# First feed-forward: its first product as Strassen over pairs of token blocks, with streamed weights

### Which function is being tuned?

```python
# q, k, v: 8 batches x 8 heads x 576 tokens x 64, float32
def attention(q, k, v):
    k_p = k.reshape(B, H, 72, 8, D).mean(axis=3)
    v_p = v.reshape(B, H, 72, 8, D).mean(axis=3)
    scores = q @ k_p.T / sqrt(D)
    scores = scores - max(scores, axis=-1)
    attn = exp(scores)
    attn = attn / (sum(attn, axis=-1) + 1e-09)
    return attn @ v_p

x = attention(q, k, v)                  # as 4608 tokens x 512
h = x @ moe_w_in                        # 512 x 2048: the "first product"
g = maximum(0.01 * h, h)
y = g @ moe_w_out                       # 2048 x 512
a, b = y @ moe2_w1, y @ moe2_w2         # 512 x 1024 each
out = ((a * b) @ moe2_w3) @ moe2_w_out
```

### Which lines change?

The first product goes over five pairs of token blocks, one of 2 x 288 and four of 2 x 504 tokens. A group covers two 128-row blocks of h and both token blocks: seven products of 6 matmuls instead of eight, with weight sums and token differences as operands. Three PSUM banks take the seven products; ScalarE and VectorE combine them to four blocks, which get the leaky step and the split. After two groups (a quarter of the 2048 rows) y's eight blocks are made with 12 matmuls each, copied to one of three SBUF buffers and stored to DRAM by GpSimd's queue; the quarters after the first are added to what lies there. The seven weight sums, in two parts, and the split rows of w_out are made by GpSimd, stored to DRAM, and loaded again for every pair of blocks. Four head pairs come before the stage, and keys and values of heads from the ninth on are pooled by GpSimd. The second feed-forward is as before, but none of its products runs within the first.

```diff
-    EARLY = PAIRS + 1
+    EARLY = PAIRS
+    SIZES = [288] + [504] * 4
+    HEADS = [8, 8, 8, 4, 0]
+    RING1 = 4
+    POOLED = EARLY + 4
...
+    wi_dram = nc.dram_tensor("w_in_sums_scratch", (STEPS // 2, 2, P, 1792), F32).ap()
+    wo_dram = nc.dram_tensor("w_out1_split_scratch", (STEPS // 4, KT, P, 4, 2, P), F32).ap()
...
+        def bank1(role, n):
+            return {"x": (3, 2)[n % 2], "y": 4, "z": 5}[role]
...
+        MOMENTS = ((0.0, "qk"), (0.05, "values"), (0.12, "scores"), (0.2, "shift"), (0.3, "load"), (0.34, "exp"),
+                   (0.42, "normalize"), (0.5, "turn0"), (0.6, "keys"), (0.66, "turn1"), (0.88, "pv"), (0.97, "store"))
...
+        def first_plan():
+            plan, n = [], EARLY
+            for pair in range(len(SIZES)):
+                units = []
+                for q in range(4):
+                    s = 4 * pair + q
+                    a, b = 2 * s, 2 * s + 1
+                    if q == 0:
+                        units += [("block", a, 0)]
+                    units += [("block", a, i) for i in range(1, 6)] + [("block", b, 0), ("block", a, 6)]
+                    units += [("block", b, i) for i in range(1, 6)] + [("out", s, 0, 0), ("block", b, 6), ("out", s, 1, 0)]
+                    if q < 3:
+                        units += [("block", a + 2, 0)]
+                    units += [("out", s, 0, 1), ("out", s, 1, 1)] + [("out", s, k, 2) for k in range(2, 8)]
+                marks = []
+                for k in range(HEADS[pair]):
+                    marks += [(96 * (k + at) / HEADS[pair], (what, n)) for at, what in MOMENTS]
+                    if pair + 1 < len(SIZES) and n + 1 == heads_stored(pair + 1):
+                        marks += [(96 * (k + 1) / HEADS[pair], ("load_x", pair + 1))]
+                    n += 1
+                if pair + 1 < len(SIZES) and not any(mark[1][0] == "load_x" for mark in marks):
+                    marks += [(4, ("load_x", pair + 1))]
+                if pair + 1 == len(SIZES):
+                    marks += [(4, ("load_y",)), (40, ("sum_y",))]
+                marks.sort(key=lambda mark: mark[0])
+                at = 0
+                for unit in units:
+                    while marks and marks[0][0] <= at:
+                        plan += [marks.pop(0)[1]]
+                    plan += [unit]
+                    at += 2 if unit[0] == "out" and unit[3] == 2 else 1
+                plan += [mark[1] for mark in marks]
+            return plan
...
+        def prep_plan():
+            plan = []
+            for q in range(4):
+                plan += [x for n in range(4 * q, 4 * q + 4) for x in (("sums", n), ("split", n))]
+                plan += [("wo", f) for f in range(4 * q, 4 * q + 4)]
+            plan += [x for n in range(2 * STEPS, 2 * STEPS + 2 * STEPS2) for x in (("sums", n - STEPS), ("split", n - STEPS))]
+            return plan + [("wf", f) for f in range(STEPS2)]
+        PREPARED = 24
...
+            def prep_split(n):
+                seven = prep_buffer(n)[:, 1:8, :].rearrange("p c m -> p (c m)")
+                rows_stored_from(min(n // 4 * 4, STEPS))
+                staged_free(min(n, STEPS), max(n - STEPS, 0))
                 pool.wait_ge(prep_sum, 4 * n + 4)
                 pool.tensor_copy(staged[:, 0, :], seven).then_inc(prep_high, 1)
                 pool.wait_ge(prep_high, n + 1)
                 pool.tensor_tensor(staged[:, 1, :], seven, staged[:, 0, :], ALU.subtract).then_inc(prep_low, 1)
                 pool.wait_ge(prep_low, n + 1)
...
+                if n < STEPS:
+                    pool.dma_start(wi_dram[n // 2, n % 2], kept).then_inc(wi_stored, DMA)
+                else:
+                    pool.dma_start(wc_dram[n // 2 - STEPS // 2, n % 2], kept).then_inc(wc_stored, DMA)
...
+            def split_wo(f):
+                high, low = staged[:, f % 2, 0:512], row_buffer(f).bitcast(F32R)
+                if f % 4 == 0:
+                    load_wo(f)
+                    staged_free(f + 4, 0)
+                if f % 4 < 3:
+                    load_wo(f + 1)
+                pool.wait_ge(wo_raw[f % 2], DMA * (f // 2 + 1))
+                pool.tensor_copy(high, row_buffer(f)).then_inc(wo_split, 1)
+                pool.wait_ge(wo_split, 2 * f + 1)
+                pool.tensor_tensor(low, row_buffer(f), high, ALU.subtract).then_inc(wo_split, 1)
+                pool.wait_ge(wo_split, 2 * f + 2)
+                for r, part in enumerate((high, low)):
+                    pool.dma_start(wo_dram[f // 4, :, :, f % 4, r, :].rearrange("m p n -> p m n"),
+                                   part.bitcast(F32).rearrange("p (m n) -> p m n", m=KT)).then_inc(wo_stored[f % 2], DMA)
...
+            def store_part(s, k):
+                pair, m, t, index = s // 4, k % 4, 1 - k // 4, 8 * s + k
+                at = START[pair] + t * SIZES[pair]
+                pool.wait_ge(part_copied, index + 1)
+                to, part = y_dram[m * P:(m + 1) * P, at:at + SIZES[pair]], y_out[:, index % 3, 0:SIZES[pair]]
+                if s % 4:
+                    pool.dma_start(to, part, accum_op=ALU.add).then_inc(part_stored[index % 3], DMA)
+                else:
+                    pool.dma_start(to, part).then_inc(part_stored[index % 3], DMA)
...
+            plan = prep_plan()
+            for what, n in plan[:PREPARED]:
+                prepare(what, n)
+            at = PREPARED
+            for what, *where in first_plan():
+                if what == "out" and where[2]:
+                    store_part(where[0], where[1])
+                often = what == "block" and where[1] in (1, 3) and at < 4 * 12
+                if (what == "out" and where[2] and where[1] % 2 or often) and at < len(plan):
+                    prepare(*plan[at])
+                    at += 1
+                if what == "values" and where[0] >= POOLED:
+                    pool_values(where[0])
+                if what == "keys" and POOLED <= where[0] + 1 < ALL_PAIRS:
+                    pool_keys(where[0] + 1)
+                if what == "sum_y":
+                    sum_y(0)
...
+            def load_wi(n):
+                sp.dma_start(ring[:, n % RING1].bitcast(F32).rearrange("p r i m -> p (r i m)"), wi_dram[n // 2 % (STEPS // 2), n % 2]
+                             ).then_inc(ring_in[n % RING1], DMA)
+            def load_wo(s, m):
+                sp.dma_start(wo[:, m].bitcast(F32).rearrange("p f r n -> p (f r n)"),
+                             wo_dram[s % 4, m].rearrange("p f r n -> p (f r n)")).then_inc(wo_in[m], DMA)
...
+            def block1(n, i):
+                pair, size = n // 8, SIZES[n // 8]
+                s_, m_, role = MADE[i]
+                if n == 0 and i == 0:
+                    pe.wait_ge(fold_copied, F2 // P)
+                if i == 0:
+                    for j in range(2):
+                        pe.wait_ge(ring_in[(2 * n + j) % RING1], DMA * ((2 * n + j) // RING1 + 1))
+                if n % 8 == 0:
+                    pe.wait_ge(x_low, 7 * pair + i + 1)
+                if i == 0 and n >= 2:
+                    pe.wait_ge(g_ready, 4 * (n - 1))
+                if i == 1 and n:
+                    pe.wait_ge(c11_added, n)
+                if i == 2 and n:
+                    pe.wait_ge(c12_added, n)
+                if i in (3, 4, 5):
+                    pe.wait_ge(made1_copied, 3 * n + i - 2)
+                if i == 6:
+                    pe.wait_ge(c22_added, n + 1)
+                dst = ps[:, bank1(role, n), 0:size]
+                for j in range(2):
+                    sh, sl = (ring[:, (2 * n + j) % RING1, r, s_, :] for r in range(2))
+                    mh, ml = (moving[:, m_, r, j, 0:size] for r in range(2))
+                    for e, (st, mv) in enumerate(((sh, mh), (sh, ml), (sl, mh))):
+                        done = pe.matmul(dst, st, mv, start=i < 3 and j == 0 and e == 0,
+                                         stop=j == 1 and e == 2, skip_group_check=True)
+                done.then_inc(made1_done, 1)
...
+            def output(s, k, part):
+                size, m, t, index = SIZES[s // 4], k % 4, 1 - k // 4, 8 * s + k
+                if part != 1:
+                    pe.wait_ge(wo_in[m], DMA * (s + 1))
+                    if index >= 2:
+                        pe.wait_ge(part_copied, index - 1)
+                for f in ((0, 1), (2, 3), range(4))[part]:
+                    pe.wait_ge(g_low, 4 * (2 * s + f // 2) + (3 if t else 4))
+                    wh, wl = (wo[:, m, f, r, :] for r in range(2))
+                    gh, gl = (gs[:, f, t, r, 0:size] for r in range(2))
+                    for e, (st, mv) in enumerate(((wh, gh), (wh, gl), (wl, gh))):
+                        done = pe.matmul(ps[:, k % 2, 0:size], st, mv, start=f == 0 and e == 0, stop=f == 3 and e == 2,
+                                         skip_group_check=True)
+                if part:
+                    done.then_inc(part_done, 1)
...
+            def copy_block1(n, i):
```

(167 more changed lines are left out.)

574 lines of the change are left out of this document (283 added, 291 removed).

### What did one profiled run look like?

One profiled execution on the slowest core, in us unless ns is written; L12 is line 12 of the kernel. 1 busy time (PEld: TensorE's weight loads), 2 busy tenths in 40 slices (PEclk: granted clock), 3 DMA queues, 4 the chain that ended last, 5 costly groups with the idle time before them and its releaser, 6 DMA issues.

```text
span 1551.9 us, 20652 instructions
## 1 busy us (share of the span) xinstructions
PE 1504.4 (97%) x7564; PEld 1239.2 (80%) x7564; DVE 928.6 (60%) x1351; ACT 444.9 (29%) x780; POOL 271.0 (17%) x282
## 2 busy tenths in 40 slices
PE   6979999999999999999999999999999999999999
PEld 4757777868787778787878888878898889888987
DVE  6768788787887877878863233442542534525423
ACT  3322232232322322223223232322222322323221
POOL 3868978420000000000000002002002001020000
PEclk9989999999999999999999999999999999999999
DMA  7854665542221312222211010464555475546532
GB/s 224 247 153 142 199 221 172 181 130 54 65 80 49 96 38 80 68 51 92 55 43 55 1 46 37 151 223 174 186 234 209 153 281 197 210 177 264 214 124 107
DMA packets 102060, 212.65 MB, mean 137 GB/s; under 512 B 44656, under 2 KB 48752, under 8 KB 102000
## 3 DMA queue, kind: packets, MB, share of 16 engines
q1 hardware_dynamic: 93552, 178.28, 33.8%
q0 software_dynamic: 8448, 33.56, 6.5%
HBM read 162.53 MB, written 49.28 MB: 136 GB/s over the span
## 4 chain that ended last, share of the span: by engine, by line
PE 85%; DVE 9%; issue 2%; ACT 2%; DMA 1%; SPq 0%; DVEq 0%; ACTq 0%
PE ps L578 45%; PE ps L726 23%; PE ps L747 13%; DVE att L1076 2%; PE ps L603 2%; PE ps L631 1%; ACT fr L825 1%; DVE fr L1103 1%; PE ps L590 1%; DVE g L1095 1%; DVE att L1039 1%; DVE att L1048 1%; DVE fr L1090 1%; DMA io<-x_scratch 1%; DVE att L1036 0%
## 5 line engine op out<-in xcount | busy, mean ns | idle before, releaser
L578 PE MATMUL ps<-fr 128*128 128x512 f32 x3648 | 862.5, 393 | 16.6 <-DVE fr L1090 7.9
L578 PEld LDWEIGHTS ps<-fr 128*128 128x128 f32 x3648 | 676.8, 188 | 174.5 <-issue 16.1
L726 PE MATMUL ps<-fr 128*128 128x448 f32 (+1 forms) x1680 | 352.9, 370 | 2.0 <-issue 2.0
L726 PEld LDWEIGHTS ps<-fr 128*128 128x128 f32 x1680 | 315.2, 188 | 37.2 <-issue 3.2
L747 PE MATMUL ps<-fr 128*128 128x512 f32 x864 | 199.4, 389 | 0.0
L373 POOL TENSOR_TENSOR att<-fr 128x896 f32<-128x896 f32 (+1 forms) x5 | 10.9, 2173 | 1018.5 <-DMA fr<-y_scratch 1018.5
L747 PEld LDWEIGHTS ps<-fr 128*128 128x128 f32 x864 | 162.2, 188 | 33.1
L1090 DVE TENSOR_TENSOR fr<-g,fr 128x512 fp32r<-128x512 f32 x144 | 110.2, 766 | 101.1 <-ACT fr L825 101.1
L1095 DVE TENSOR_TENSOR g<-g,ps 128x512 f32<-128x512 f32 x144 | 98.4, 683 | 117.6 <-ACT g L825 116.4
L825 ACT ACTIVATE att<-ps 128x448 f32<-128x448 f32 (+4 forms) x226 | 100.5, 460 | 218.7 <-PE ps L726 133.2
L825 ACT ACTIVATE fr<-g 128x512 fp32r<-128x512 f32 x144 | 91.0, 632 | 251.5 <-DVE g L1095 249.4
(11 more groups left out here) (68 smaller groups left out, 871.5 us busy)
## 6 DMA issues: line engine op xcount, KB each, us to landing
fr<-w_w_sums_scratch SPq DMA_DIRECT2D x80, 896.0 KB, 5.7
fr<-w_w_out_split_scratch SPq DMA_DIRECT2D x40, 512.0 KB, 8.2
w_w_sums_scratch<-fr POOLq DMA_DIRECT2D x16, 896.0 KB, 4.6
att<-in_k SPq DMA_DIRECT2D x32, 288.0 KB
att<-in_v SPq DMA_DIRECT2D x32, 288.0 KB
att<-in_q SPq DMA_DIRECT2D x64, 144.0 KB
x_scratch<-att SPq DMA_DIRECT2D x32, 288.0 KB, 2.1
io<-x_scratch SPq DMA_DIRECT2D x9, 1024.0 KB, 5.4
```

The costliest lines, as they stand in the source:

```text
L578: last = pe.matmul(dst, s_, m_, start=start and j == 0 and e == 0, stop=stop and j == len(terms) - 1 and e == 2)
L726: done = pe.matmul(dst, st, mv, start=i < 3 and j == 0 and e == 0, stop=j == 1 and e == 2, skip_group_check=True)
```

### What were the times without the change?

| | |
|---|---|
| median of 3 runs | 1554.44 us (1551.18 to 1556.06) |
| the profiled execution, its time | 1553.55 us |
| its span | 1551.9 us |
| TensorE matmul busy | 1504.4 us, 97% of the span |
| VectorE busy | 928.6 us, 60% |
| ScalarE busy | 444.9 us, 29% |
| GpSimd busy | 271.0 us, 17% |
| DMA | 212.65 MB, 137 GB/s on average |
| chain that ended last | TensorE 85%, VectorE 9%, issue 2%, ScalarE 2%, DMA 1% |

### What happened to the run time?

Run time went up by 15.5%.

The changed kernel takes 1,793.65 us (median of 4 runs, 1,789.76 to 1,801.62) against 1,554.93 us (median of 4 runs too): 1.155 times the time before, 95% interval 1.150 to 1.159, and 239 us slower.

A forecast was written before the change was run, and what follows sets the result against it. TensorE was taken to bound the changed stage: 1,554 less 61 for matmuls, less 10 for the shorter start, plus 35 to 40 of waits, about 1,518 us; 1,484 to 1,562 us held 8 times in 10, faster 0.76.

The forecast's parts named there:

- 3.3 us for splitting a slab: GpSimd, beside the new stage: 3.3 us to split each slab, for 32 slabs and 16 row blocks.
- The 61 us off TensorE: New stage: matmuls of 756 us in place of the old nine tiles' 817 remove 61 us from the path.
- The estimated 228 ns at 504 columns: TensorE's matmuls in the long pairs of blocks: 228 ns each, for 2,880 of them.
- the 140 ns at 288: TensorE's matmuls in the short pair of blocks: 140 ns each, for 720 of them.
- The 10 us for a shorter start: Ahead of the stage: one attention head less may give another 5 to 10 us; the sum took 10.
- The 25 us for the short pair of blocks: The 288-column pair, with eight heads, most weight preparation and short matmuls: 25 us expected lost.
- The 15 us at all other quarters: The other quarters and changes of pair in the new stage: 15 us expected lost.
- on top of an engine already at 80%: VectorE in the new stage: eleven passes instead of eight for the same four blocks of results, with it already 80% busy.
- 35 to 40 us of waits: New stage: waits added to the sum, from 25 us in the 288-column pair and 15 at other quarters and pair changes.
- The counter-case: Adding stores land later than 8 us, some 5 us lost in each of twenty quarters, short pair loses 40: about 1,620 us.

### Why was the prediction wrong?

- **The forecast was 1,518 us, faster by 36; the kernel took 1,793.65, slower by 239 us.** The main cause: attention's passes and the splitting of the weights, both threaded through the new stage, stop TensorE, and most stops are paid twice, as idle time and as a lower clock behind them. In the stage, the first feed-forward with attention beside it, TensorE idles 212 us instead of 14; about 144 us of that ended with a pass of VectorE. Its 3,600 matmuls are busy for 851 us; with attention and splitting left out they took 781, and the long pairs of blocks (2 x 504 tokens) ran with TensorE 99 to 100% busy.
- **Which feeders.** With neither the attention nor the splitting of weights, the stage took 794 us. The splitting taken out alone left 1,051, the attention taken out alone left 953, and with both in it was 1,145; the old stage took 897. About 95 us of the attention are its own matmuls, which the old kernel paid too. So of 1,145: 794 for the feed-forward, 95 for attention's matmuls, 162 for the waits and the slower clock that attention brings (1,051 - 794 - 95), and 93 for the splitting on top. Attention's part is the larger, and the two overlap: with the splitting left in, removing attention brings only 96 us beside its own matmuls. The 794 holds 29 us more than expected in the short pair (2 x 288 tokens), some of it perhaps from stores that leaving the splitting out brings forward; then the 93 us are too few.
- **How attention costs.** A head pair costs 9.2 us of the stage ((1,051 - 794) / 28) for 3.4 us of matmuls. With the splitting left out, 128 of the 142 us that TensorE still idled in the stage ended with a pass of VectorE. In the old stage TensorE idled only 14 us in all, for 27 head pairs, with VectorE at 70% busy and the same passes a head, the pooling of keys and values besides. The old order gave VectorE a step of 24 matmuls (about 5.6 us) between the results it had to free; the new one asks for a bank after every few products of six matmuls (1.4 us each), while normalization and six transposes (6.2 us in one instance, with a 5.31 us stop of TensorE) stand ahead in the same queue. Seven of nine transposes left out gave 39 us. Letting the product of probabilities and values go without waiting for them gave 6, within the spread of the kernel's runs, because the wait moved to the next passes of VectorE, ScalarE and GpSimd. Spreading the heads evenly over the blocks gave 22 us with the splitting out, and lost 15 with it in. So it is the head's passes inside this stage, more than where its last product or its head pair stands. Of these passes only the transposes were tried alone; what VectorE's others, ScalarE's and GpSimd's pooling cost each is open. That the product banks, with no second buffer, are the reason was argued from the waits, not tried by giving them one.
- **How the splitting costs.** The prediction took 3.3 us for splitting a slab, two passes, and these do take 3.3 us. But in the trace ten slabs and eight row blocks took until 178.7 us, 9.8 us each, with loads, sums, stores and the waits for both (a slab that waits for nothing took 7.4 us), and the first store of y stood behind them: 42 us of ScalarE and 29 us of TensorE. With the stores given to ScalarE, plain and not adding, the kernel still took 1,759.4 us, 34 less. That the 263 us left in the first pair are the supply of weights, together with attention, is argued: there the queue that loads the weights waited 50 us for split rows of w_out to be stored.
- **The terms of the sum.** The 61 us off TensorE: with attention and splitting left out the new matmuls are busy for 781 us by the same kind of row, so 36 us, not 61. The estimated 228 ns at 504 columns was 232 to 233, and the 140 ns at 288 was 146 and 165 in the two products, there with the short pair's clock at 0.89. The 10 us for a shorter start were right (the stage began 11 us earlier). The 25 us for the short pair of blocks: it took 282 us, 120 more than the 134 without splitting and attention and its eight heads' 27 us of matmuls. The 15 us at all other quarters (a quarter of the 2048 rows each) and changes of pair: the three long pairs with attention took 697 us, 136 more than 493 and the 68 us of their 20 heads. The 25 and 15 us together give 1,523; 1,518 takes 35.
- **The step that failed** is the one that went from busy shares to waits: that VectorE's added passes come "on top of an engine already at 80%" was noted, and then 35 to 40 us of waits were written down without a look at how long VectorE may be away before TensorE stops. In their place came 198 us more of idle time in the stage, and some 70 us of slower matmuls, for which the sum had no term. VectorE even got less loaded (60% of the stage instead of 70%), and TensorE waited for it all the same.
- **The counter-case named the wrong part.** It had adding stores landing late in every quarter, for 1,620 us. In the fifth pair, with 24 adding stores and TensorE 99% busy, they cost nothing; the 120 adding stores landed in a median of 5.5 us. ScalarE did stop for a free buffer of y, as it said, for 115 us in 20 waits, but never in the fifth pair; the longest, 42 us, was for a store behind weight preparation in GpSimd's queue. With plain stores from ScalarE 28 us of these waits were left, and the kernel was 34 us faster.
- Even without these waits, the change had little to give: 794 + 95 = 889 us against 897 for the stage, or an estimated 860 had the short pair taken the 105 us expected of it.

### What carries over to other kernels?

When a product is replaced by one with fewer matmuls but more, shorter steps, ask of every feeder how long it may be away before TensorE stops, and lay that beside the longest run of other work in its in-order queue; a busy share does not tell it. That this is what the old order had and the new one lacked is argued here from the waits. A Strassen stage that runs at 99% alone need not do so with attention threaded through it. Preparation that shares a queue with stores should be timed from load to landed store (9.8 us a piece here, against 3.3 us of passes for a slab). Where two feeders may hold an engine, leave out each alone and both together: here the two alone gave 191 and 93 us of the stage, and both together 351, since each alone hides a part of the other.

### What did the runs show of the hardware?

A lower clock followed most stops of TensorE. Windows of the kernel after, ahead of the 5.31 us stop and behind it (TensorE's busy us first; the clock stands before the DMA share):

```profile
460.00:466.00 6.00, 6.00 (x29) 4.98 (x27) 5.53 (x10) 2.91 (x6) 0.00 (x0) 1.00 0.95 349
473.80:476.40 2.60, 2.60 (x6) 2.15 (x7) 2.46 (x5) 0.62 (x1) 0.00 (x0) 0.50 0.00 0
476.50:479.00 2.50, 2.50 (x8) 1.98 (x7) 2.11 (x4) 1.10 (x2) 0.00 (x0) 0.50 0.46 118
479.00:481.00 2.00, 2.00 (x11) 1.32 (x11) 0.12 (x1) 1.01 (x2) 0.00 (x0) 0.98 0.99 416
```

The granted clock goes from 1.00 to 0.50, that is from 2.4 to 1.2 GHz, stays there for the 5 us behind the stop, in which TensorE is busy throughout, and is back at 0.98 in the 2 us after them. In the last four pairs TensorE has 25 stops of over 1 us; the clock was 1.00 in the 2.5 us ahead of each, and behind 20 of them lower, 0.50 behind ten. The 851 against 781 us of matmuls give an estimate of what this cost in the stage. The Trainium skill's page "TensorE: Matmul & The Clock Gate", in "What's actually happening", has these two levels and idleness as what brings the lower one; this trace agrees, with 0.50 behind the stop. In the first pair the mean clock was 0.72, in the fifth 1.00.

Some of VectorE's passes took longer while GpSimd split weights. The subtraction of two token blocks in SBUF (1,008 columns) took 1,515 ns on average with all of GpSimd's work and 1,440 with only the attention left out, but 1,204 both with only the splitting left out and with both out. The subtraction that makes the low part of g from two SBUF buffers (504 columns) took 769 and 694 ns, with all and with both left out. A combining pass that reads a product bank and one SBUF buffer (L1349 in the changed kernel) took 677 to 679 ns in all four.
